# The experts' last output half in two blocks of 128 columns, with weights, picks, outputs and stores of their own

**Profile.** The page is one execution under the profiler, slowest core; times in us unless marked ns, Lnnn a source line. Parts: engine busy times, 40 slices in busy tenths (PEclk is TensorE's granted clock), DMA queues, the critical chain, the costliest instruction groups (busy, mean ns, idle before and its releaser), DMA issues. The chain is left out here.

```text
span 817.2 us, 13705 instructions
## 1 busy us (share of the span) xinstructions
PE 771.6 (94%) x5264; PEld 626.8 (77%) x5264; DVE 463.8 (57%) x956; ACT 315.2 (39%) x653; POOL 177.0 (22%) x112
## 2 busy tenths in 40 slices
PE   6879999999999999999999999999999999998776
PEld 2338878787877777899999999999899999984323
DVE  7997767766676766776544544443443353445223
ACT  7966565656665756342211211211111121133212
POOL 6774345434553350010100100100010000000000
PEclk9999999999999999999999999999999999999997
DMA  6899444246226301610100100010000017681999
GB/s 199 250 342 337 186 157 149 77 146 213 77 106 202 108 18 53 192 41 1 39 1 1 39 2 1 0 39 1 1 1 0 1 52 256 214 304 33 353 352 318
DMA packets 52480, 99.26 MB, mean 121 GB/s; under 512 B 6208, under 2 KB 22336, under 8 KB 50368
## 3 DMA queue, kind: packets, MB, share of 16 engines
q1 hardware_dynamic: 52416, 98.39, 36.1%
HBM read 82.97 MB, written 15.41 MB: 120 GB/s over the span
## 5 line engine op out<-in xcount | busy, mean ns | idle before, releaser
L988 ACT ACTIVATE g_hi<-g 128x384 fp32r<-128x384 f32 x96 | 50.5, 526 | 302.9 <-DVE g L953 302.9
L949 DVE TENSOR_SCALAR neg<-h,alpha 128x384 f32<-128x384 f32 x96 | 59.3, 618 | 181.6 <-PE h L914 181.2
L820 ACT ACTIVATE prob<-prob,nmax 128x576 f32<-128x576 f32 x128 | 98.9, 773 | 94.9 <-DVE nmax L770 94.8
L770 DVE CUSTOM_DVE_ANT_0 prob<-scores,bias 128x576 f32<-128x576 f32 x128 | 91.6, 753 | 67.7 <-PE scores L698 53.8
L914 PE MATMUL h<-x_hi,w_in_hi 128*128 128x384 f32 x384 | 129.7, 338 | 0.0
L914 PE MATMUL h<-x_hi,w_in_lo 128*128 128x384 f32 x384 | 129.0, 336 | 0.0
L914 PE MATMUL h<-x_lo,w_in_hi 128*128 128x384 f32 x384 | 129.0, 336 | 0.0
L929 PE MATMUL y<-w_out_hi,g_hi 128*128 128x512 f32 x288 | 112.5, 391 | 0.0
L929 PE MATMUL y<-w_out_hi,g_lo 128*128 128x512 f32 x288 | 112.1, 389 | 0.0
L929 PE MATMUL y<-w_out_lo,g_hi 128*128 128x512 f32 x288 | 112.1, 389 | 0.0
L698 PE MATMUL scores<-k_hi,q_st 128*128 128x288 f32 x336 | 97.0, 312 | 3.3 <-DVE nmax L770 2.2
(11 more groups left out here) (151 smaller groups left out, 1227.9 us busy)
## 6 DMA issues: line engine op xcount, KB each, us to landing
expert_weights<-moe_w_dram SPq DMA_DIRECT2D x24, 1024.0 KB, 7.9
qk_raw<-qk_dram SPq DMA_DIRECT2D x16, 1184.0 KB, 5.7
expert_weights<-moe_w_dram SPq DMA_DIRECT2D x16, 512.0 KB, 9.2
bias_rows<-out_sb SPq DMA_DIRECT2D x24, 288.0 KB, 4.3
v<-v_dram SPq DMA_DIRECT2D x16, 320.0 KB, 2.9
bias<-bias_rows SPq DMA_DIRECT2D x16, 288.0 KB, 3.3
x_raw<-inverses SPq DMA_DIRECT2D x12, 384.0 KB, 5.1
out_dram<-xx SPq DMA_DIRECT2D x18, 256.0 KB, 3.7
```

The source lines that it names most:

```text
L770: dve.tensor_tensor_reduce(out=self.prob_of(s).rearrange("p (a b) -> p a b", a=2), in0=self.scores[n % 2][:, :, 0:HALF], in1=ak.bias[:, s] ...
L820: act.activation(self.prob_of(s), self.prob_of(s), ACT.Exp, bias=self.nmax[:, k:k + 1], scale=-1.0, accum_out=keep.total[:, u % 2, col:col ...
L949: dve.tensor_scalar(self.neg[n % 2][:], bank, 0.0, keep.alpha[:, f:f + 1], ALU.min, ALU.mult).then_inc(self.neg_made, 1)
L988: act.activation(self.g_hi[n % 3][:], self.g[n % 2][:], ACT.Copy).then_inc(self.g_hi_made, 1)
```

**Starting point.**

| | before |
|---|---|
| median of 3 runs (lowest to highest) | 820.01 us (818.77 to 820.04) |
| the profiled execution's own time | 818.93 us |
| its span in the trace | 817.2 us |
| PE busy | 771.6 us (94%) |
| DVE busy / ACT busy | 463.8 us (57%) / 315.2 us (39%) |
| HBM read / written | 82.97 MB / 15.41 MB |
| DMA packets, of them under 2 KB | 52480, 22336 |
| expert weights, 1024 KB issues | x24, 7.9 us to landing |
| expert weights, 512 KB issues | x16, 9.2 us to landing |
| last stores, 256 KB issues | x18, 3.7 us to landing |

**Computes.**

```python
logits = x @ phi                                  # 2304 tokens, 512 columns; 32 slots
d = softmax(logits, axis=0);  slot_input = d.T @ x            # (32, 512)
for e in range(8):                                # 4 slots each
    h = maximum(slot_input[e] @ w1[e], 0)         # w1[e] 512 x 1024
    slot_out[e] = h @ w2[e]                       # w2[e] 1024 x 512
c = softmax(logits, axis=1)
return c @ slot_out                               # 2304 x 512, f32
```

**Modification.** The last group's second layers now have three column blocks, of 256, 128 and 128 columns. The weights of each block are loaded on their own, the last block's with semaphores of its own. Each block has its own pick, its own round of 18 token tiles and its own 9 stores, and the matmuls of the next block stand between the token tiles of the one before. The weights' loads of the two new blocks have rows of 512 bytes instead of 1 KB and are 16 of 256 KB instead of 8 of 512 KB; the stores have rows of 512 bytes too and are 18 of 128 KB instead of 9 of 256 KB. Some outputs go to another, free buffer.

```diff
+LAST_BLOCKS = ((0, 256), (256, 128), (384, 128))
...
+def load_last_block(sp, keep, weights, w2, n, i):
+    first, width = LAST_BLOCKS[n]
+    k, at = 2 + first // 256, first % 256
+    place = expert_tile(weights, i, k)
+    for f in range(2):
+        row = P * (2 * i + f)
+        source = w2[ABREAST:EXPERTS, row:row + P, first:first + width]
+        sp.dma_start(place[:, :, 256 * f + at:256 * f + at + width],
+                     source.rearrange("e p f -> p e f")
+                     ).then_inc(keep.last_in[i] if n == len(LAST_BLOCKS) - 1 else keep.experts_in[k][i], 16)
...
-                for n in range(4, 4 * groups):
+                for n in range(4, 6):
                     for i in range(4):
                         sp.wait_ge(weights_used, used_after(n - 4, i))
                         load_expert_tile(sp, mk, weights, w1, w2, n // 4, n % 4, i)
-                for col in range(2):
+                for n in range(len(LAST_BLOCKS)):
+                    for i in range(4):
+                        sp.wait_ge(weights_used, used_after(2 + LAST_BLOCKS[n][0] // 256, i))
+                        load_last_block(sp, mk, weights, w2, n, i)
+                for n in range(len(LAST_BLOCKS)):
                     for t in range(0, tiles, 2):
                         for moved in out_moved:
-                            sp.wait_ge(moved, half_tiles * col + t // 2 + 1)
-                        rows = out[P * t:P * (t + 2), 256 * col:256 * (col + 1)]
+                            sp.wait_ge(moved, half_tiles * n + t // 2 + 1)
+                        rows = out[P * t:P * (t + 2), block_cols(n)]
+                        room, at, cols = out_place(n, t)
                         sp.dma_start(rows.rearrange("(t p) d -> p t d", p=P),
-                                     halves_of_x2[:, out_place(col, t):out_place(col, t) + 2, :]).then_inc(out_stored, 16)
+                                     room[:, at:at + 2, cols]).then_inc(out_stored, 16)
...
-                pick_slots(1, slice(0, 256), 1)
-                pe.wait_ge(c_lo_made, chunks)
-                pe.wait_ge(slots_made, 1)
-
-                for t in range(tiles):
-                    give_out(0, t)
-                    if t % 5 == 4 or t == tiles - 1:
-                        last_layers(1, t // 5)
-                pick_slots(1, slice(256, D_MODEL), 2)
-                pe.wait_ge(slots_made, 2)
-                for t in range(tiles):
-                    give_out(1, t)
+                for n in range(len(LAST_BLOCKS)):
+                    pick_slots(1, block_cols(n), 1 + n)
+                    if n == 0:
+                        pe.wait_ge(c_lo_made, chunks)
+                    pe.wait_ge(slots_made, n + 1)
+                    for t in range(tiles):
+                        give_out(n, t)
+                        if n + 1 < len(LAST_BLOCKS) and (t % 5 == 4 or t == tiles - 1):
+                            last_layers(n + 1, t // 5)
```

More of the change, by code:

```diff
@@ L124, in __init__ @@
         self.inv_stored = [sem(f"inv_stored{k}") for k in range(2)]
+        self.last_in = [sem(f"last_in{i}") for i in range(4)]
         self.experts_in = [[sem(f"experts_in{k}_{i}") for i in range(4)] for k in range(4)]
@@ L251, in load_expert_tile @@
     place = expert_tile(weights, i, k)
[L252 to L258, removed]
     if k < 2:
@@ L1117, in piece_tiles, with block_cols, out_place @@
             return [STRIPS * c + q for c in PIECES[k] for q in range(pack_tiles(c))]
-        def out_place(col, t):
-            return (10 + tiles * col + t) % (2 * tiles)
+        def block_cols(n):
+            first, width = LAST_BLOCKS[n]
+            return slice(first, first + width)
+        first_free = 10
+        late_out = [x.rearrange("p (t d) -> p t d", d=256) for x in c_flat]
+        def out_place(n, t):
+            first, width = LAST_BLOCKS[n]
+            at = first_free + tiles * (first // 256) + t
+            room, at = (halves_of_x2, at) if at < 2 * tiles else (late_out[(at - 2 * tiles) // 6], (at - 2 * tiles) % 6)
+            return room, at, slice(first % 256, first % 256 + width)
         def used_after(n, i=3):
@@ L1133, in _ @@
                         load_expert_tile(sp, mk, weights, w1, w2, n // 4, n % 4, i)
-                for col in range(2):
+                for n in range(len(LAST_BLOCKS)):
[3 more added lines that the diff above has]
+                for n in range(len(LAST_BLOCKS)):
                     for t in range(0, tiles, 2):
                         for moved in out_moved:
-                            sp.wait_ge(moved, half_tiles * col + t // 2 + 1)
-                        rows = out[P * t:P * (t + 2), 256 * col:256 * (col + 1)]
+                            sp.wait_ge(moved, half_tiles * n + t // 2 + 1)
+                        rows = out[P * t:P * (t + 2), block_cols(n)]
+                        room, at, cols = out_place(n, t)
                         sp.dma_start(rows.rearrange("(t p) d -> p t d", p=P),
-                                     halves_of_x2[:, out_place(col, t):out_place(col, t) + 2, :]).then_inc(out_stored, 16)
-                sp.wait_ge(out_stored, 16 * tiles)
+                                     room[:, at:at + 2, cols]).then_inc(out_stored, 16)
+                sp.wait_ge(out_stored, 16 * half_tiles * len(LAST_BLOCKS))
             @block.tensor
@@ L1214, in second_layers, with last_layers @@
                         last.then_inc(weights_used, 1)
-                def last_layers(col, i):
-                    pe.wait_ge(weights_in[2 + col][i], 16 + 32)
+                def last_layers(n, i):
+                    first, width = LAST_BLOCKS[n]
+                    k, at = 2 + first // 256, first % 256
+                    if n < len(LAST_BLOCKS) - 1:
+                        pe.wait_ge(weights_in[k][i], 16 + 32)
+                    else:
+                        pe.wait_ge(mk.last_in[i], 32)
                     for f in range(2):
@@ L1221, in last_layers, with give_out @@
                         for e in range(ABREAST):
-                            last = pe.matmul(y_bank[1][SLOTS * e:SLOTS * (e + 1), 256 * col:256 * (col + 1)],
+                            last = pe.matmul(y_bank[1][SLOTS * e:SLOTS * (e + 1), block_cols(n)],
                                              hidden_t[half][:, P * block + SLOTS * e:P * block + SLOTS * (e + 1)],
-                                             expert_tile(weights, i, 2 + col)[:, e, 256 * f:256 * (f + 1)],
+                                             expert_tile(weights, i, k)[:, e, 256 * f + at:256 * f + at + width],
                                              start=i == 0 and f == 0, stop=i == 3 and f == 1)
                     last.then_inc(weights_used, 1)
-                def give_out(col, t):
-                    n = tiles * col + t
-                    when(pe, out_moved[t % 2], n // 2 - 1)
+                def give_out(n, t):
+                    m = tiles * n + t
+                    when(pe, out_moved[t % 2], m // 2 - 1)
                     at = slice(P * (t % in_chunk), P * (t % in_chunk + 1))
-                    pe.matmul(out_bank[n % 4][:, 0:256], c_split[t // in_chunk][:, at],
-                              slots[:, 256 * col:256 * (col + 1)], start=True, stop=True).then_inc(out_done, 1)
+                    pe.matmul(out_bank[m % 4][:, 0:LAST_BLOCKS[n][1]], c_split[t // in_chunk][:, at],
+                              slots[:, block_cols(n)], start=True, stop=True).then_inc(out_done, 1)
                 turn(0)
@@ L1425, in _ @@
                 take_hidden(3)
[L1426 to L1430, removed]
+                for n in range(len(LAST_BLOCKS)):
+                    cols = block_cols(n)
+                    take_low(1, cols, 1 + n)
+                    dve.wait_ge(picked, groups + n)
                     dve.tensor_tensor(slots[:, cols], gather_bank[0:3 * SLOTS, cols], slots[:, cols].bitcast(F32),
@@ L1433, in _ @@
                     for t in range(1, tiles, 2):
[L1434 to L1437, removed]
+                        m = tiles * n + t
+                        dve.wait_ge(out_done, m + 1)
+                        room, at, place = out_place(n, t)
+                        dve.tensor_copy(room[:, at, place], out_bank[m % 4][:, 0:LAST_BLOCKS[n][1]]).then_inc(out_moved[1], 1)
             @block.scalar
@@ L1492, in _ @@
                 take_layers(1)
-                for col in range(2):
-                    cols = slice(256 * col, 256 * (col + 1))
-                    take_high(1, cols, 6 + col)
+                for n in range(len(LAST_BLOCKS)):
+                    take_high(1, block_cols(n), 6 + n)
                     for t in range(0, tiles, 2):
[L1497 to L1500, removed]
+                        m = tiles * n + t
+                        act.wait_ge(out_done, m + 1)
+                        room, at, place = out_place(n, t)
```

(1 more changed line is left out.)

**Outcome.** The edit cost 0.55% of the run time.

The change makes the kernel slower by half a per cent: 824.5 us (median of 6 runs, 823.24 to 825.14) against 820.02 us (6 runs, 817.44 to 820.84) for the kernel before. The ratio is 1.0055, with a 95% interval of 1.0034 to 1.0077. The profiled execution took 825.14 us, its span is 823.4 us.

The account below looks back on a forecast made before the run. The prediction took the last 50 us to be bound by the one DMA queue: +2.5 us for weights, +1.4 for stores, -1.1 for a filled hole, +2.8 us in sum. It forecast 822.7 us, range 820.0 to 825.8.

Parts of the forecast that it names:

- the sum: Last 50 us: weights' short rows +2.5 us, stores' short rows +1.4, filled hole -1.1, together +2.8 us.
- All of it in a queue that then has no hole: End of the kernel: the whole +2.8 us falls in the one DMA queue, which stays full once the hole is filled.
- The rate of the short rows: Second-half weights and stores: 512-byte rows estimated at 288 GB/s, so 4.2 MB of weights take 14.6 us instead of 12.1.
- The stores: Last 2.4 MB of stores, in rows of 512 bytes: 8.2 us instead of 6.8.
- The hole of 1.1 us: Queue gap of 1.35 us at about 75 GB/s before the last nine stores; middle block's stores fill it, about 1.1 us less.

Follow-up runs that it names:

- even halves: The kernel before's two blocks of 256 columns each; with the extra unread matmuls in TensorE's waits it took 818.77 us, ratio 0.9974.
- Repairing the loads: Three-block kernel with extra matmuls, six more in a new wait, and the last two blocks' weights loaded together in rows of 1 KB: 821.68 us, ratio 1.0039.
- repairing the stores: Three-block kernel with extra matmuls, its last two blocks' outputs stored together in rows of 1 KB once the last block is done: 820.4 us, ratio 1.0025.

**Why the prediction was right, and where its reasons were not.**

The forecast was slower by 2.7 us, 822.7 with a range of 820.0 to 825.8; measured were 824.5 us, slower by 4.5. The direction and the range held. The reasons held only in part, and that the time fell into the range is partly luck: the sum had two faults, and the range was wide enough for both.

**What set the measured time is a chain of engine work at half of TensorE's clock, and the prediction had no term for the clock.** In the changed kernel TensorE waited from 788 to 790 us for the first block's last weights (0.15 of 2 us busy). Then the granted clock was 0.50 (1.2 GHz) to the end, against 1.00 (2.4 GHz) from 780 to about 806 us in the profiled execution before. Sixteen matmuls of 256 columns took 1.93 us instead of 1.07, and those of 128 columns 1.01 instead of the 0.57 that they take at the full clock. With 22 matmuls whose products nobody reads put into its waits, the clock stayed full to 812 us and the changed kernel took 821.0 us instead of 824.5. The Trainium skill ("TensorE: Matmul & The Clock Gate", part 1) says that the engine's default is the lower clock and that activity releases it. The fall behind a wait agrees; a release under the work that followed isn't seen, for the clock stayed at 0.50 from 790 to 820 us while the records show TensorE busy for 26.93 of 30.10 us.

**Not all of that is a cost of the change, for the kernel before loses its clock too.** It did so in 62 of its 101 executions (median 820.9 us, against 817.4 for the 39 with a mean clock of 0.985 or more), and the changed kernel in all six. With those unread matmuls in both kernels the change cost 2.2 us by the medians (821.0 against 818.8) and 2.6 by the ratios; executions of like clock are 3.1 to 3.3 us apart. So at equal clock the change costs 2.2 to 3.3 us, near the forecast 2.7, and the remaining 1 to 2 us are the clock's.

**"All of it in a queue that then has no hole" is the step that failed for the kernel as it stands.** In the changed kernel the queue ran at 153, 108 and 110 GB/s from about 811 to 818 us, and the chain held no transfer after 789.8 us. The end was set by 30.0 us of engine work: the second layers' matmuls, three picks and 54 token tiles. The prediction had seen this list, but put the end of the last copy at about 816 us; it was at 819.8. It took the before kernel's durations, most of them at the full clock, and looked at the engines only for their direction. Loading the two new blocks' weights in rows of 1 KB again, with everything else as changed, gave 824.3 us: in this kernel the short rows of the weights cost nothing. With the clock kept by the unread matmuls the step was right: the queue had no hole, the last copy was done at 814.7 us, and stores were issued until 820.2.

**The rate of the short rows was about right, and their price is real where the chain waits for them.** The estimate was 288 GB/s from a straight line through 2 KB and 1 KB; six slices of the changed kernel have a mean of 288, and in the two-block kernel with short rows four stretches from 790 to 804 us ran at 254 to 285. There, with the clock kept, short rows in the second half's weights alone cost 2.1 us by the medians (820.9 against 818.8) and 4.3 by the ratios; predicted were 2.5. The Trainium skill ("DMA: Bandwidth & Descriptors", specifications) gives 512 bytes as the least transfer for the full rate. Here it isn't so: 288 GB/s for 512 bytes, 348 for 1 KB and 388 for 2 KB, and the measurement decides.

**The stores were mis-sized.** They were taken to be limited by row length (8.2 us for all). Stores of 128 KB came at one in 0.53 us, which is 247 GB/s or 9.5 us for all, with the transfer engines 0.86 to 0.89 busy; 0.465 us of it was the issue itself. Splitting the second half's stores alone, clock kept, cost 1.4 us by the medians and 3.1 by the ratios.

**The hole of 1.1 us was there to be filled.** With the clock kept, three blocks filled it, and the change still cost 2.2 us or more. Two blocks of 320 and 192 columns filled it without rows of 512 bytes and took 816.5 us with the clock kept, 0.27% less than the kernel before (interval 0.09 to 0.45). Against even halves with the clock kept this is 2.3 us by the medians, but nothing by the ratios to each chip's own kernel before, and the kernel differs in load order and output places too; so the gain of the split is not shown.

What stays open: how the 2.2 to 3.3 us at equal clock divide between queue and engines. Repairing the loads gave 821.7 us and repairing the stores 820.4, against 821.0, with intervals of some 0.2% on each side. The traces show queue and engines ending close together; the shares were not separated. Nor was it tried to repair both at once, or to put the outputs back into their former places.

**What to carry to other kernels.**

When a chain of engine work is the rival of a full queue, cost it at the clock that it will get, and not at that of the profile before: look for the waits of TensorE ahead of it, and for the spread of the mean granted clock over many executions. If it falls behind a wait, matmuls into a spare bank in that wait are a quick test, and may be the fix. And when the kernel before is itself a mixture of two kinds of executions, compare like with like: a median of the mixture moves with the share of each kind.

Cutting the last piece finer shortens the tail only while the pieces stay long in bytes and in rows. Moving the cut (320/192) keeps the number of pieces and of rows; it did no harm here, and may have gained, where cutting again lost.

**What was not expected of the hardware.**

- The lower clock is no brief affair: it lasted from 790 us to the end of the span at 823.4, and up to 819.9 us the records show TensorE 90% busy under it (26.93 of 30.10 us).
- The kernel before has two kinds of executions. 39 of 101 had a mean granted clock of 0.985 or more and a median of 817.4 us; 62 were below it, with a median of 820.9. The extra matmuls brought the mean to 0.986 or more in all 12 executions of the kernel before, four of which still took over 820 us.
- Transfers of 128 KB from one engine's queue came at one in 0.53 us, with the transfer engines not full (0.86 to 0.89).
